# Reordering batch 0's attention units on TensorE, ScalarE and GpSimd, with three warm-ups a unit

**Trace summary.** One profiled execution on the slowest core, in us unless ns is written; L12 is line 12 of the kernel. 1 busy time (PEld: TensorE's weight loads), 2 busy tenths in 40 slices (PEclk: granted clock), 3 DMA queues, 4 the chain that ended last, 5 costly groups with the idle time before them and its releaser, 6 DMA issues.

```text
span 701.3 us, 15668 instructions
## 1 busy us (share of the span) xinstructions
PE 685.5 (98%) x6372; PEld 649.7 (93%) x6372; DVE 335.5 (48%) x547; ACT 248.3 (35%) x519; POOL 250.6 (36%) x244
## 2 busy tenths in 40 slices
PE   6899999999999999999999999999999999999998
PEld 3578989999999999999999999999999999999998
DVE  6755555534556525555523221575444543554522
ACT  4444633333333323433323333445322431432220
POOL 3444863311323311332311365254621632553221
PEclk9859999999999999999999999999999999999999
DMA  9614410600511501412100435031023004102201
GB/s 285 196 37 134 145 53 21 169 3 3 145 40 51 140 2 34 122 34 75 38 2 35 161 110 168 1 124 40 7 69 112 22 0 135 67 0 67 68 0 68
DMA packets 25226, 52.36 MB, mean 75 GB/s; under 512 B 2129, under 2 KB 18001, under 8 KB 25169
## 3 DMA queue, kind: packets, MB, share of 16 engines
q1 hardware_dynamic: 25168, 51.52, 24.1%
HBM read 42.08 MB, written 9.44 MB: 73 GB/s over the span
## 4 chain that ended last, share of the span: by engine, by line
PE 92%; DVE 3%; ACT 1%; issue 0%; POOL 0%; DVEq 0%; ACTq 0%
PE banks L636 23%; PE banks L661 21%; PE banks L1007 20%; PE banks L1079 5%; PE banks L925 5%; PE banks L382 3%; PE banks L459 2%; PE banks L982 2%; PE banks L474 2%; PE banks L415 2%; PE banks L464 2%; PE banks L1366 1%; PE banks L583 1%; DVE state L440 1%; DVE tokiL L246 1%; PE banks L588 1%
## 5 line engine op out<-in xcount | busy, mean ns | idle before, releaser
L647 DVE SCALAR_TENSOR_TENSOR hidL<-banks,hidH 128x384 fp32r<-128x384 f32 x96 | 53.4, 556 | 125.5 <-ACT hidH L643 125.4
L636 PE MATMUL banks<-uH,w1H 128*128 128x384 f32 x288 | 102.5, 356 | 0.0
L636 PE MATMUL banks<-uL,w1H 128*128 128x384 f32 x288 | 97.2, 337 | 0.1
L636 PE MATMUL banks<-uH,w1L 128*128 128x384 f32 x288 | 97.0, 337 | 0.0
L661 PE MATMUL banks<-hidH,w2H 128*128 128x384 f32 x288 | 96.7, 336 | 0.0
L661 PE MATMUL banks<-hidH,w2L 128*128 128x384 f32 x288 | 96.5, 335 | 0.0
L661 PE MATMUL banks<-hidL,w2H 128*128 128x384 f32 x288 | 96.2, 334 | 0.0
L643 ACT ACTIVATE hidH<-banks 128x384 fp32r<-128x384 f32 x96 | 47.1, 490 | 105.4 <-PE banks L636 105.4
L351 POOL TENSOR_TENSOR ident_q<-qka_sb,rel 112x384 f32<-112x384 f32 x31 | 31.3, 1009 | 83.5 <-DVE rel L337 83.5
L1065 POOL TENSOR_TENSOR u2L<-x_res,u2H 128x384 fp32r<-128x384 f32 x24 | 24.5, 1020 | 95.5 <-ACT u2H L1059 95.5
L636 PEld LDWEIGHTS banks<-uH,w1H 128*128 128x128 f32 x288 | 54.5, 189 | 3.2
(11 more groups left out here) (126 smaller groups left out, 1461.0 us busy)
## 6 DMA issues: line engine op xcount, KB each, us to landing
qka_sb<-qka SPq DMA_DIRECT2D x32, 507.1 KB, 6.7
v_sb<-v_nat SPq DMA_DIRECT2D x32, 144.0 KB, 6.7
stage<-w SPq DMA_DIRECT2D x6, 768.0 KB, 6.5
x_dram<-u_t SPq DMA_DIRECT2D x8, 576.0 KB, 3.8
x_f<-x_dram SPq DMA_DIRECT2D x12, 384.0 KB, 4.1
x_res<-x_dram SPq DMA_DIRECT2D x8, 576.0 KB, 4.3
out_t<-stage SPq DMA_DIRECT2D x24, 192.0 KB, 1.9
stage<-tok_r_t SPq DMA_DIRECT2D x3, 768.0 KB, 4.5
```

The source lines that it names most:

```text
L636: last = nc.tensor.matmul(ps[:, 0:HALF], w[:, f, P * k:P * (k + 1)], x[half][:, k, :], start=(i == 0), stop=(i == 3 * DM_TILES - 1))
L647: nc.vector.scalar_tensor_tensor(hidL[s % 2][:], hid_ps[s % 2][:, 0:HALF], 0.0, hidH[s % 2][:].bitcast(F32), ALU.max, ALU.subtract).then_i ...
```

**Timings so far.**

| | before |
|---|---|
| median of 3 runs | 701.73 us (698.33 to 702.81) |
| profiled execution, its own time | 703.01 us |
| its span in the profile | 701.3 us |
| TensorE matmul busy | 685.5 us (98%) |
| VectorE / ScalarE / GpSimd busy | 335.5 / 248.3 / 250.6 us |
| mean granted TensorE clock | 0.983 of full speed |

**Reference program.**

```python
def _attn_ref(q, k, v, alpha):
    for t in range(S):
        state = alpha[:, :, t, :, None] * state + np.einsum('bhd,bhe->bhde', k[:, :, t], v[:, :, t])
        y[:, :, t] = np.einsum('bhd,bhde->bhe', q[:, :, t], state)

def _moe_ref(x, U, V, w_ch1, w_ch2):
    xt = x.transpose(0, 2, 1)
    h = xt @ U @ V                       # U: 768 x 32, V: 32 x 768
    u = x + h.transpose(0, 2, 1)
    return u + np.maximum(u @ w_ch1, 0.0) @ w_ch2     # hidden width 1536

def _moe2_ref(x, w_theta, w_tok_r, w_tok_i, w_ch):
    theta = x @ w_theta
    y = w_tok_r @ (x * cos(theta)) + w_tok_i @ (x * sin(theta))
    u = x + y
    return u + np.maximum(u @ w_ch, 0.0)
```

**Modification.** On ScalarE the next unit's key copies now stand ahead of the weight parts and of the ends of the unit after next. On TensorE the next unit's `pe_state` moves between the first and the second output lot, and the scores of the next unit follow the second lot directly. Three warm-ups a unit replace two. The low part of V moves from VectorE to GpSimd and runs with that of U one unit later, at unit 6, ahead of that unit's weight part; one weight part moves from unit 6 to unit 7.

```diff
-        EARLY_AT = (range(0, 0), range(0, 0), range(0, 1), range(1, 2), range(2, 3), range(3, 4), range(4, 6), range(6, 8))
+        EARLY_AT = (range(0, 0), range(0, 0), range(0, 1), range(1, 2), range(2, 3), range(3, 4), range(4, 5), range(5, 8))
-        KEEP_WARM = 2
+        KEEP_WARM = 3
         def pool_small_lo(pool):
-            pool.wait_ge(S["small_hi"], 2)
+            pool.wait_ge(S["small_hi"], 5)
+            pool.wait_ge(S["partL_done"], EARLY_AT[UNITS - 3].stop)
+            r = slice(RANK, 2 * RANK)
+            nc.gpsimd.tensor_tensor(v_rep[r, :], v_raw[r, :], v_hi[r, :].bitcast(F32), ALU.subtract
+                                    ).then_inc(S["small_lo"], 1)
+            pool.wait_ge(S["small_lo"], 1)
             for a in range(2):
...
-        def dve_small_lo(dve):
-            dve.wait_ge(S["small_hi"], 5)
-            r = slice(RANK, 2 * RANK)
-            nc.vector.tensor_tensor(v_rep[r, :], v_raw[r, :], v_hi[r, :].bitcast(F32), ALU.subtract
-                                    ).then_inc(S["small_lo"], 1)
...
+                if u == UNITS - 2:
+                    pool_small_lo(pool)
                 for i in EARLY_AT[u]:
                     part_lo(pool, i)
-                if u == UNITS - 3:
-                    pool_small_lo(pool)
...
                 act_updates(act, 0, u)
-                if u + 2 < UNITS:
-                    act_ends(act, 0, u + 2)
                 if u + 1 < UNITS:
                     act_k_nat(act, 0, u + 1)
                 for i in EARLY_AT[u]:
                     part_hi(act, i)
+                if u + 2 < UNITS:
+                    act_ends(act, 0, u + 2)
...
-            dve_small_lo(dve)
...
-            for u in range(UNITS):
-                pe_state(pe, 0, u)
-                if u + 1 < UNITS:
-                    pe_scores(pe, 0, u + 1).then_inc(S["scores_ready"], 1)
+            pe_state(pe, 0, 0)
+            for u in range(UNITS - 1):
+                pe_scores(pe, 0, u + 1).then_inc(S["scores_ready"], 1)
                 if u < UNITS - 2:
                     keep_warm(KEEP_WARM)
-                elif u == UNITS - 2:
+                else:
                     pe.wait_ge(S["u_loaded"], 32)
                     pe.wait_ge(S["y_done"], UNITS - 3)
                     first_g(pe, bank[7], slice(0, EARLY_G), range(CPH))
                     lr_turn(pe, 0, 0, 0).then_inc(S["first_turned"], 1)
-                else:
-                    pe.wait_ge(S["y_done"], UNITS - 2)
-                    first_g(pe, bank[7], slice(0, EARLY_G), range(CPH, TOK_TILES)).then_inc(S["early_g_ready"], 1)
-                    pe.wait_ge(S["y_done"], UNITS - 1)
-                    lr_turn(pe, 0, 0, 1).then_inc(S["first_turned"], 1)
-                    lr_turn(pe, 0, 0, 2).then_inc(S["first_turned"], 1)
-                    first_g(pe, bank[2], slice(EARLY_G, MODEL), range(CPH))
-                pe_output(pe, 0, u)
+                pe_output_first(pe, 0, u).then_inc(S["half_done"], 1)
+                pe_state(pe, 0, u + 1)
+                pe.wait_ge(S["half_done"], half_count(0, u))
+                pe_output_second(pe, 0, u)
+            pe.wait_ge(S["y_done"], UNITS - 2)
+            first_g(pe, bank[7], slice(0, EARLY_G), range(CPH, TOK_TILES)).then_inc(S["early_g_ready"], 1)
+            pe.wait_ge(S["y_done"], UNITS - 1)
+            lr_turn(pe, 0, 0, 1).then_inc(S["first_turned"], 1)
+            lr_turn(pe, 0, 0, 2).then_inc(S["first_turned"], 1)
+            first_g(pe, bank[2], slice(EARLY_G, MODEL), range(CPH))
+            pe_output(pe, 0, UNITS - 1)
```

**After the run.** New time over old: 0.995, so faster.

| | before | after |
|---|---|---|
| median of 13 runs | 700.64 us (698.13 to 702.81) | 696.58 us (694.86 to 700.21) |
| ratio | | 0.995, 95% interval 0.993 to 0.997 |
| profiled execution: its own time, span | 703.01, 701.3 us | 696.95, 695.2 us |
| mean granted clock of the profiled execution | 0.983 | 0.998 |
| start of the first mixer matmul (first L636 row) | 63.66 us | 59.16 us |

The account below looks back on a forecast made before the run. TensorE alone was taken to set batch 0's 5.8 us unit; with the clock holding, four units gain 4.1 us, units on both sides lose some 0.3 us each, net 3.5 to 4 us: 698.0 us, between 693.5 and 705.0.

Parts of the forecast that it names:

- wait for VectorE's state scan: In batch 0's attention, TensorE idles 0.73 us per full-clock unit before the change; this wait should go.
- ring: Batch 0's state scan hangs on ScalarE's ends and key copies; key copies first shorten this loop, removing the 0.73 us wait.
- the 7.3 us: Cost of each of three half-speed units before the change, 22.0 us together, with the clock at half until about 50 us.
- The unit at full clock: One batch 0 unit after the change: 4.6 + 0.8 + 0.6 - 0.2 = 5.8 us, set by TensorE alone; 5.3 us before.
- 4.6 us of TensorE's work: What TensorE needs of a 5.3 us unit before, from the first output lot to the last warm-up.
- 0.8 for the warm-up: A third warm-up in each unit adds 2 x 0.39 = 0.8 us on TensorE.
- 0.6 for the exposed output copy: Scores right behind the second output lot wait for ScalarE's copy: 0.41 us copy, 0.14 us after, 0.6 us with the start.
- The clock: Expected to hold instead of falling to half from the 26 us window until about 50 us; 4.1 us gained if so.
- The four units: Batch 0's units from 21.93 to 49.25 us shrink from 27.3 to 23.2 us if the clock holds.
- the gain of batch 0 arrives at the end: TensorE is busy without a break behind the first 60 us, so their gain or loss reaches the end nearly whole.
- The other side: ScalarE's small copies in unit 2 leave a hole, the clock falls: about 707 us; slower by over 1% had chance 0.14.
- The low parts: Small low parts on GpSimd come early enough to delay nothing; the 1.6 us freed on VectorE is off the path.

Follow-up runs that it names:

- the first experiments: Follow-up runs beside the kernel before, opening with the changed kernel with two warm-ups a unit instead of three: 694.04 us, ratio 0.990 to the kernel before.

**Why the prediction came out right, and where its steps were wrong.**

The main cause of the measured 4.1 us is one reordering on ScalarE: the next unit's key copies ahead of the ends of the unit after next. Put alone into the kernel before, with two warm-ups, it took 693.52 us against 701.30 us, ratio 0.988 (0.986 to 0.990). The rest of the change takes a part of that back, so that 696.58 us remain.

**The kernel before.** The prediction said that a full-clock unit of 5.3 us holds a wait for VectorE's state scan, that the scan hangs in a ring through ScalarE's ends and key copies, and that the key copies first would shorten it. This was right, and its effect was larger than stated. The ring also ran over VectorE's mask, and TensorE waited a second time in each unit, between the second output lot and the state updates, until that mask had ended (mask until 23.66 us, updates from 23.76 us). With ScalarE's order alone a unit took 4.5 us, 0.8 us less. And 5.3 us held only for the first units: with GpSimd's weight parts beside it the decay scan in the ring took 1.75 us and not 0.96 us, and the state scans stood 6.1 us apart. So of the 7.3 us that the prediction put down to the half clock in later units, 6.1 us were the ring's; with the old order at full clock (three warm-ups, nothing else changed) these units took 6.0 to 6.7 us.

**The unit at full clock.** The prediction added 4.6 us of TensorE's work, 0.8 for the warm-up, 0.6 for the exposed output copy and took off 0.2, giving 5.8 us. Measured were 5.2 us. The step that failed is the 4.6 us "TensorE needs": it held the wait for the mask, and it held the waiting for the last matmuls of the first lot. The moved state updates fill that room; from the start of the first lot to the end of the second TensorE took 1.8 us with them in between (22.21 to 23.98) and 1.7 us without them before (21.93 to 23.62). The third warm-up, put at 0.8 us, added 0.65 us by the starts of the units (5.23 against 4.58 us with two). The exposed copy was sized well: 0.59 us idle in front of the scores. The new order of TensorE pays with it for what it gains: with ScalarE's new order and two warm-ups the kernel took 694.04 us with the rest of the new order and 693.52 us without it, with three warm-ups 696.58 and 696.19 us. Both differences are within the spread of the runs. TensorE's order without ScalarE's gave nothing at all (701.71 us, ratio 1.000).

**The clock.** The prediction expected it to hold "since more of each unit is warm-up and the long idle goes". In the profile it fell all the same, near 31 us, and was back at 35.06 us, where the outputs took their full-clock 0.75 us, instead of about 50 us; five of the 13 runs had a mean clock of 1.0. Of the two reasons given, the warm-up finds no support in the runs of this kernel: with two warm-ups instead of three in the new order the mean clock of four runs was 0.9965 against 0.997 in 13, and the time 694.04 us against 696.58 us. The third warm-up costs here about 2.5 us, since TensorE no longer waits and it adds its own length to each unit (5.2 against 4.6 us). It did some good in the old order, where it filled idle time: alone it took the mean clock from 0.989 to 0.997 and the time to 699.32 us, ratio 0.997.

**The sum.** The four units forecast at 23.2 us took 23.3 us. This agreement is luck: three of them were 0.6 us shorter than estimated, and the one in which the clock fell took 7.6 us (27.44 to 35.06) instead of 5.8 us, 0.61 us of it a stop of TensorE that no row explains. The units ahead of the four lost 0.3 us, as forecast; those behind them gained 0.7 us, where 0.3 us of loss was forecast (from the sixth unit's outputs to the first mixer matmul 14.4 us before, 13.7 us after). The forecast of 698.0 us lies 1.4 us above the measured median and 4.1 us were gained where 3.5 to 4 were forecast. That the gain of batch 0 arrives at the end was right: from the first mixer matmul to the end all eight profiled kernels took 636.0 to 636.1 us, or 637.5 to 637.6 us where the clock fell once more near 92 us. The profiled executions differ by more, 6.1 us: 4.5 us at the first mixer matmul (63.66 and 59.16 us) and 1.6 us behind it, because that of before was also at half clock for some 3 us near 92 us, where its warm mixer matmuls took 0.52 us each and not 0.34; the kernel after, with a like idle time of TensorE there (4.35 us busy in 80 to 86 us), kept full clock.

**The other side.** The forecast for slower, 707 us, wanted three half-speed units. After the change half clock lasted about one unit.

**How much is clock, how much is ring.** Some profiles had full clock in every stretch from 8 us to the first mixer matmul, so they show the order by itself. That matmul started at 59.31 us in the old order with three warm-ups, whose third cost nothing (units of 5.3 us either way), and at 54.36 us with ScalarE's order alone and two warm-ups: 5.0 us for the ring. The runs say about the same. In the kernel before the time goes with the mean clock: beside the first experiments it took 702.8 to 703.2 us at 0.983, and 698.3 us in the one run at 0.998. With ScalarE's order alone the runs at 0.998 took 693.2 to 693.7 us, some 4.9 us less; a pair at 0.995 gives 3.5 us (698.04 and 694.56 us). So of the 7.8 us by which the medians differ 3.5 to 5 us come from the shorter ring and the rest from the clock being at half less often. It is an estimate, as the clock is a rounded mean, does not say where the clock fell, and one run stands for before in each pair.

With three warm-ups part of the ring's gain is given back, since they now add their own length. The first mixer matmul started at 56.41 us in the changed kernel with the low parts put back, again at full clock up to it, 2.9 us ahead of the old order's 59.31 us. In runs with a mean clock of 1.0 the changed kernel took 694.9 to 695.9 us (five runs) and the old order with three warm-ups 697.1 us (one run), 1.2 to 2.2 us more. So of the 4.1 us measured, by this estimate, some 1 to 3 us are the ring and the rest is the clock.

**The low parts.** They were called off the path, and nothing speaks against it: put back they gave 696.51 us, against 696.58 us with them moved.

**What to carry to other kernels.**

When two engines wait for each other in a ring, look which operation in an in-order engine is only needed later, and put the one that the ring needs first: here moving one copy of 0.7 us behind one of 0.4 us was worth more than the whole change. Filler matmuls were free here only while the engine would have waited anyway; when a reordering removes the wait, take filler out again and measure, instead of adding more. Before a span of an engine's rows is taken as its work, look for waits inside it that the idle column shows as "issue" or does not show at all, by asking when the inputs of each group were ready.

**What the runs showed of the hardware.**

How long the clock is at half differs from run to run of one kernel: the mean granted clock of 13 runs of the kernel before lay between 0.983 and 0.998, and their times between 703.18 and 698.16 us. The Trainium skill, in "TensorE: Matmul & The Clock Gate", section "Part 1: The HAM clock gate", says that the monitor's window runs freely and that one kernel therefore has a varying number of slow matmuls at its start. These runs vary likewise, though here in later falls. The levels agree as well: 1.56 us for four recorded warm-up matmuls at 1.0 and 2.93 us at 0.50, which are the levels of 2.4 and 1.2 GHz.

The busy share of TensorE did not tell by itself whether the clock falls. In the kernel before, 4.13 of 6 us busy in 26 to 32 us went with a fall. In the kernel before with three warm-ups alone, the stretch of 38 to 44 us kept full clock with 4.24 us busy (busy time by stretch, TensorE's column is the second, the clock the seventh):

```profile
38.00:44.00 6.00, 4.24 (x97) 3.01 (x96) 4.72 (x6) 4.14 (x8) 3.29 (x4) 1.00 0.00 0
```

What made TensorE stop for 0.61 us in front of the second lot near 29 us in the kernel after is named by no row; the profile says only "issue". This and what precisely triggers the fall stay open.

A state scan on VectorE that takes 0.93 us early in batch 0 took 5.1 to 5.2 us in all these kernels once in the early mixer stage, while GpSimd scaled queries and then subtracted weight parts beside it. Timeline of the kernel after:

```profile
80.88 5.13 DVE L440 TENSOR_TENSOR_SCAN state<-updates,ends 112x384 f32<-112x384 f32 x1
...
82.28 4.54 POOL L229 TENSOR_TENSOR w1L<-stage,w1H 128x384 fp32r<-128x384 f32 x4
```

The Trainium skill, in "GPSIMD Engine Reference", section "8. Key points", says that GpSimd shares its SBUF interfaces with VectorE, and names contention with VectorE's instructions that have two SBUF inputs. The scan has two such inputs, so the rows fit it; no run here took GpSimd's work away from beside the scan.
